# Start of an attention and expert kernel: loads in pieces, masks in fewer steps, extra transposes, a flag made on another engine

## The diff under test

Six things differ, all of them before or at the first batches.

1. The first 256 columns of q and k of pair 0 are loaded as pieces of their own, with a semaphore of their own, ahead of the rest.
2. The loads of the gate weights, the bias and the modality ids are issued by SyncE (SP), behind the loads of q, k and v, and no longer by ACT.
3. The mask takes two DVE operations for each tile shape once the limits are there, where it took three; one of the operations ahead of the limits differs as well.
4. The flag `near_i` is made by POOL, ahead of clearing `to_rows` and of the other constants, where DVE made it ahead of the masks.
5. The scores of batch 1 go to banks 4 to 7 and are made ahead of the branch on the flag; the scores of batch 2 wait for the masks of batch 0 alone and stand ahead of `turn_probs(0)`.
6. PE turns the identity into a bank that nobody reads: 14 times before the scores of batch 0, 12 times before those of batch 1, and 8 times before `turn_probs(0)`.

```diff
+        def score_bank(n, hd):
+            return (4, 7, 5, 6)[2 * n - 4 + hd] if n in (2, 3) else 2 * (n % 2) + hd
@@ SP
-            for g in range(2):
-                load_qk(g)
-                load_v(g)
+            FIRST = 2 * P
+            sp.dma_start(qT[0][:, 0:FIRST], q_t[0, :, 0:FIRST]).then_inc(qk_first, 16)
+            sp.dma_start(kT[0][:, 0:FIRST], k_t[0, :, 0:FIRST]).then_inc(qk_first, 16)
+            sp.dma_start(qT[0][:, FIRST:S], q_t[0, :, FIRST:S]).then_inc(qk_loaded[0], 16)
+            sp.dma_start(kT[0][:, FIRST:KW], k_t[0, :, FIRST:KW]).then_inc(qk_loaded[0], 16)
+            load_v(0)
+            load_qk(1)
+            load_v(1)
+            sp.wait_ge(to_rows_cleared, 1)
+            for hd in range(2):
+                sp.dma_start(to_rows[D * hd:D * hd + D, :, 2 * D + E * hd:2 * D + E * hd + E],
+                             w_gate.rearrange("(a b d) e -> b d a e", b=2, d=D)[hd, :, :, :]).then_inc(gate_w_loaded, 16)
+            sp.dma_start(bias_in[:, :, :], ...).then_inc(consts_loaded, 16)
+            sp.dma_start(mod_i[:, :, :]...).then_inc(consts_loaded, 16)
@@ POOL, after own_block
+            pool.wait_ge(bounds_made, 1)
+            pool.tensor_scalar(fits[:, 0:1], bounds[:, 0:1], float(SK), None, ALU.is_le)
+            pool.tensor_scalar(fits[:, 1:2], bounds[:, 1:2], float(P + 1), None, ALU.is_le)
+            step(pool.tensor_scalar(fits[:, 2:3], bounds[:, 1:2], 1.0, None, ALU.is_ge))
+            step(pool.tensor_tensor(fits[:, 0:1], fits[:, 0:1], fits[:, 1:2], ALU.mult))
+            step(pool.tensor_tensor(fits[:, 0:1], fits[:, 0:1], fits[:, 2:3], ALU.mult))
+            pool.tensor_copy(near_i[:, :], fits[:, 0:1]).then_inc(near_ready, 1)
             step(pool.memset(to_rows[:, :, :], 0.0))
             pool.sem_inc(to_rows_cleared, 1)
@@ PE
             def scores(k):
                 if k >= 2:
-                    pe.wait_ge(masked_ready, 4 * (k - 1) + 4)
+                    pe.wait_ge(masked_ready, 4 if k == 2 else 4 * k)
...
-                    if t == 0:
+                    if n == 0:
+                        pe.wait_ge(qk_first, 32)
+                    if n == 2 or t == 0 and g:
                         pe.wait_ge(qk_loaded[g % 2], 32 * (g // 2) + 32)
...
+            def keep_warm(count, at):
+                for _ in range(count):
+                    pe.transpose(bank[at][:, 3 * P:4 * P], ident[:, :], ident[:, :])
+
             pe.wait_ge(ident_made, 1)
+            keep_warm(14, 6)
             scores(0)
+            keep_warm(12, 6)
+            scores(1)
             pe.wait_ge(near_ready, 1)
...
             with pe.If(near > 0):
-                pe.wait_ge(masked_ready, 4)
-                scores(1)
+                scores(2)
+                pe.wait_ge(masked_ready, 6)
+                keep_warm(8, 4)
+                pe.wait_ge(masked_ready, 8)
                 turn_probs(0)
-                scores(2)
                 pe.wait_ge(gate_w_loaded, 32)
                 pe.wait_ge(consts_made, 1)
@@ ACT
-            act.wait_ge(to_rows_cleared, 1)
-            for hd in range(2):
-                act.dma_start(to_rows[...], w_gate...).then_inc(gate_w_loaded, 16)
-            act.dma_start(bias_in[...], ...).then_inc(consts_loaded, 16)
-            act.dma_start(mod_i[...], ...).then_inc(consts_loaded, 16)
@@ DVE
                 step(dve.tensor_scalar(rel[:, t, 0:n], key_at[:, t, 0:n], -1.0, query_at[:, t:t + 1], ALU.mult, ALU.add))
-                step(dve.tensor_scalar(kept[:, t, 0:n], rel[:, t, 0:n], 0.0, None, ALU.is_ge))
+                step(dve.scalar_tensor_tensor(rel[:, t, 0:n], rel[:, t, 0:n], -1.0e6, rel[:, t, 0:n], ALU.mult, ALU.max))
 
             def make_mask(t):
-                step(dve.scalar_tensor_tensor(kept[:, t, 0:n], rel[:, t, 0:n], bounds[:, 1:2], kept[:, t, 0:n], ALU.is_lt, ALU.mult))
-                step(dve.scalar_tensor_tensor(kept[:, t, 0:n], key_at[:, t, 0:n], bounds[:, 0:1], kept[:, t, 0:n], ALU.is_lt, ALU.max))
-                step(dve.tensor_scalar(masks[:, t, 0:n], kept[:, t, 0:n], -NEG, NEG, ALU.mult, ALU.add))
+                step(dve.tensor_scalar(kept[:, t, 0:n], rel[:, t, 0:n], bounds[:, 1:2], NEG, ALU.is_ge, ALU.mult))
+                step(dve.scalar_tensor_tensor(masks[:, t, 0:n], key_at[:, t, 0:n], bounds[:, 0:1], kept[:, t, 0:n], ALU.is_ge, ALU.mult))
...
-            step(dve.tensor_scalar(fits[:, 0:1], bounds[:, 0:1], float(SK), None, ALU.is_le))
-            step(dve.tensor_scalar(fits[:, 1:2], bounds[:, 1:2], float(P + 1), None, ALU.is_le))
-            step(dve.tensor_scalar(fits[:, 2:3], bounds[:, 1:2], 1.0, None, ALU.is_ge))
-            step(dve.tensor_reduce(fits[:, 0:1], fits[:, :], AX.X, ALU.min))
-            dve.tensor_copy(near_i[:, :], fits[:, 0:1]).then_inc(near_ready, 1)
+            dve.sem_inc(bounds_made, 1)
 
             make_mask(0)
             make_mask(1)
```

More of the change, by code:

```diff
@@ L243, in build_program @@
         qk_loaded = [sem(f"qk_loaded{i}") for i in range(2)]
-        qk_free = sem("qk_free")
+        qk_free, qk_first = sem("qk_free"), sem("qk_first")
+        bounds_made = sem("bounds_made")
         v_loaded = [sem(f"v_loaded{i}") for i in range(2)]
@@ L327, in load_v @@
                 sp.dma_start(v_sink[g % 2][:, :], v_s[g, :, :]).then_inc(v_loaded[g % 2], 16)
-            for g in range(2):
-                load_qk(g)
-                load_v(g)
+            FIRST = 2 * P
[10 more added lines that the diff above has]
+                             w_gate.rearrange("(a b d) e -> b d a e", b=2, d=D)[hd, :, :, :]).then_inc(gate_w_loaded, 16)
+            sp.dma_start(bias_in[:, :, :], modality_bias.rearrange("(o m) e -> o m e", o=1)
+                          .broadcast_to([P, 2, E])).then_inc(consts_loaded, 16)
+            sp.dma_start(mod_i[:, :, :].rearrange("p t w -> p (t w)"), mod_t.bitcast(I32)).then_inc(consts_loaded, 16)
             def rows(w):
@@ L567, in scores @@
                         rows = slice(D * hd, D * hd + D)
-                        pe.matmul(bank[2 * (n % 2) + hd][:, 0:win_of(t)], qT[g % 2][rows, t * P:(t + 1) * P],
+                        pe.matmul(bank[score_bank(n, hd)][:, 0:win_of(t)], qT[g % 2][rows, t * P:(t + 1) * P],
                                   kT[g % 2][rows, win_at(t):win_at(t) + win_of(t)], start=True, stop=True
@@ L1162, in causal, with mask @@
                 step(dve.tensor_scalar(rel[:, t, 0:n], key_at[:, t, 0:n], -1.0, query_at[:, t:t + 1], ALU.mult, ALU.add))
-                step(dve.tensor_scalar(kept[:, t, 0:n], rel[:, t, 0:n], 0.0, None, ALU.is_ge))
+                step(dve.scalar_tensor_tensor(rel[:, t, 0:n], rel[:, t, 0:n], -1.0e6, rel[:, t, 0:n], ALU.mult, ALU.max))
             def make_mask(t):
                 n = win_of(t)
-                step(dve.scalar_tensor_tensor(kept[:, t, 0:n], rel[:, t, 0:n], bounds[:, 1:2], kept[:, t, 0:n], ALU.is_lt, ALU.mult))
-                step(dve.scalar_tensor_tensor(kept[:, t, 0:n], key_at[:, t, 0:n], bounds[:, 0:1], kept[:, t, 0:n], ALU.is_lt, ALU.max))
-                step(dve.tensor_scalar(masks[:, t, 0:n], kept[:, t, 0:n], -NEG, NEG, ALU.mult, ALU.add))
-            def mask(k):
-                for n in (2 * k, 2 * k + 1):
+                step(dve.tensor_scalar(kept[:, t, 0:n], rel[:, t, 0:n], bounds[:, 1:2], NEG, ALU.is_ge, ALU.mult))
+                step(dve.scalar_tensor_tensor(masks[:, t, 0:n], key_at[:, t, 0:n], bounds[:, 0:1], kept[:, t, 0:n], ALU.is_ge, ALU.mult))
+            def mask(k, units=2):
+                for n in (2 * k, 2 * k + 1)[-units:]:
                     t = n % QT
@@ L1179, in mask @@
                         dve.tensor_tensor_reduce(
-                            out=masked[n % 2][:, hd, 0:win_of(t)], in0=bank[2 * (n % 2) + hd][:, 0:win_of(t)],
+                            out=masked[n % 2][:, hd, 0:win_of(t)], in0=bank[score_bank(n, hd)][:, 0:win_of(t)],
                             in1=masks[:, min(t, 2), 0:win_of(t)], scale=-SCALE, scalar=3.0e38, op0=ALU.add, op1=ALU.min,
```

## What the kernel has to compute

```python
def _attn_ref(q, k, v, n_sink, window):          # q, k, v: 4 x 8 x 768 x 64; n_sink 4, window 128
    scores = scale * np.matmul(q, k.transpose(0, 1, 3, 2))
    rel = pos[:, None] - pos[None, :]
    keep = (pos[None, :] < n_sink) | ((rel >= 0) & (rel < window))
    scores = np.where(keep, scores, -1e9)
    a = np.exp(scores - np.max(scores, axis=-1, keepdims=True))
    a = a / (np.sum(a, axis=-1, keepdims=True) + 1e-09)
    return np.matmul(a, v)

def _moe_ref(x, modality_id, w_gate, modality_bias, w1, w2):   # x: 3072 x 512, 8 experts, F = 1024
    logits = x @ w_gate + modality_bias[modality_id]
    e_idx = np.argmax(logits, axis=1)
    ...
    for e in range(E):
        mask = e_idx == e
        h = np.maximum(x[mask] @ w1[e], 0.0)
        out[mask] = gate_w[mask, None] * (h @ w2[e])

def _moe2_ref(x, w1, w2, w3, w_out):             # 512 -> 768 -> 512
    return np.maximum(np.maximum(x @ w1, x @ w2), x @ w3) @ w_out
```

## Baseline

| | value |
|---|---|
| time, median of 3 runs | 951.82 us (950.67 to 952.88) |
| profiled execution: its own time | 952.68 us |
| profiled execution: span of the core | 951.1 us |
| PE busy | 918.1 us (97%) |
| DVE / ACT / POOL busy | 383.8 / 309.8 / 136.8 us |
| granted TensorE clock, mean | 0.993 |
| chain that ended last | PE 91%, DMA 4%, DVE 2%, issue 1%, POOL 1% |
| PE busy from 0 to 8 us / 8 to 12 / 12 to 16 / 16 to 20 / 20 to 24 / 24 to 30 | 0.63 / 1.03 / 3.78 / 3.62 / 3.47 / 6.00 us |
| PE busy from 40 to 80 us | 39.98 us |

### One profiled run, no edit

The page is one execution under the profiler, slowest core; times in us unless marked ns, Lnnn a source line. Parts: engine busy times, 40 slices in busy tenths (PEclk is TensorE's granted clock), DMA queues, the critical chain, the costliest instruction groups (busy, mean ns, idle before and its releaser), DMA issues.

```text
span 951.1 us, 15323 instructions
## 1 busy us (share of the span) xinstructions
PE 918.1 (97%) x5140; PEld 748.1 (79%) x5140; DVE 383.8 (40%) x1176; ACT 309.8 (33%) x759; POOL 136.8 (14%) x228
## 2 busy tenths in 40 slices
PE   5999999969999999999999899999999999999996
PEld 3787878744788888888888788888888888888885
DVE  6778787847532224422225752123022122121220
ACT  5777777733311113311113631112112112112111
POOL 3112322223032222220001000100100100001001
PEclk9999999979999999999999999999999999999999
DMA  4455644364611113611111210201101000000001
GB/s 143 153 189 186 234 130 152 102 238 177 222 45 44 45 44 89 220 45 44 44 44 46 71 44 0 89 1 45 44 0 55 33 0 22 23 1 34 12 1 47
DMA packets 30702, 75.06 MB, mean 79 GB/s; under 512 B 4864, under 2 KB 6960, under 8 KB 30640
## 3 DMA queue, kind: packets, MB, share of 16 engines
q1 hardware_dynamic: 20096, 46.41, 14.9%
q0 software_dynamic: 8992, 26.80, 8.0%
q10 hardware_dynamic: 1552, 1.10, 0.4%
HBM read 52.77 MB, written 21.52 MB: 78 GB/s over the span
## 4 chain that ended last, share of the span: by engine, by line
PE 91%; DMA 4%; DVE 2%; issue 1%; POOL 1%; ACT 0%; POOLq 0%; DVEq 0%
PE bank L646 23%; PE bank L648 23%; PE bank L647 23%; PE bank L568 5%; PE bank L615 4%; PE bank L582 4%; PE bank L590 2%; PE bank L675 2%; PE bank L703 2%; DMA xr<-x_sorted 2%; PE bank L641 1%; PE bank L603 1%; PE bank L712 1%; PE bank L769 1%; DMA x_sorted<-x_rows,pos 1%
## 5 line engine op out<-in xcount | busy, mean ns | idle before, releaser
L648 PE MATMUL bank<-yT_hi,m_lo 128*128 128x512 f32 x432 | 168.2, 389 | 0.0
L647 PE MATMUL bank<-yT_lo,m_hi_b 128*128 128x512 f32 x288 | 112.1, 389 | 0.0
L646 PE MATMUL bank<-yT_hi,m_hi_b 128*128 128x512 f32 x288 | 112.1, 389 | 0.0
L1588 DVE TENSOR_TENSOR b_sb<-bank,a_sb 128x512 f32<-128x512 f32 x36 | 24.9, 691 | 192.5 <-PE bank L648 192.5
L648 PEld LDWEIGHTS bank<-yT_hi,m_lo 128*128 128x128 f32 x432 | 81.1, 188 | 16.9
L1076 ACT ACTIVATE gT_hi<-g_sb 128x512 fp32r<-128x512 f32 x36 | 22.8, 632 | 198.2 <-DVE g_sb L1591 198.2
L550 POOL DMA_INDIRECT out<-o_sb,marks_by_row x24 | 23.3, 972 | 382.8 <-ACT o_sb L1091 328.0
L646 PE MATMUL bank<-w_hi,xT_hi 128*128 128x512 f32 x192 | 76.3, 397 | 0.0
L646 PE MATMUL bank<-w_hi,hT_hi 128*128 128x512 f32 x192 | 76.0, 396 | 0.0
L648 PE MATMUL bank<-w_hi,xT_lo 128*128 128x512 f32 x192 | 75.0, 391 | 0.0
L648 PE MATMUL bank<-w_hi,hT_lo 128*128 128x512 f32 x192 | 74.9, 390 | 0.0
(11 more groups left out here) (227 smaller groups left out, 1571.4 us busy)
## 6 DMA issues: line engine op xcount, KB each, us to landing
w_sb<-in_moe_w SPq DMA_DIRECT2D x6, 2048.0 KB, 11.2
xr<-x_sorted POOLq DMA_DIRECT2D x28, 256.0 KB
y_dense<-y POOLq DMA_DIRECT2D x26, 256.0 KB, 2.4
kT<-in_k_t SPq DMA_DIRECT2D x16, 400.0 KB, 7.0
qT<-in_q_t SPq DMA_DIRECT2D x16, 384.0 KB, 5.7
v_in<-in_v_p SPq DMA_DIRECT2D x16, 384.0 KB, 3.0
yr<-y_dense SPq DMA_DIRECT2D x6, 1024.0 KB, 5.6
m_sb<-in_moe_w SPq DMA_DIRECT2D x6, 768.0 KB
```

The lines of the kernel that those rows point to most:

```text
L646: pe.matmul(psum, a_hi, b_hi, start=first, stop=False)
L647: pe.matmul(psum, a_hi, b_lo, start=False, stop=False)
L648: return pe.matmul(psum, a_lo, b_hi, start=False, stop=last)
L1588: dve.tensor_tensor(b_sb[:, f % 2, :], bank[b0 + 1][:, :], a_sb[:, f % 2, :], ALU.max).then_inc(b_kept, 1)
```

## Timing with the edit

The edit hardly moved the run time (-0.46%).

| | before | after |
|---|---|---|
| time, median of 5 runs each | 952.13 us (950.67 to 952.88) | 947.82 us (946.50 to 949.69) |
| ratio of the times | | 0.9954 (95% interval 0.9939 to 0.9970) |
| profiled execution: own time / span | 952.68 / 951.1 us | 948.35 / 946.6 us |
| PE busy from 0 to 8 us / 8 to 12 / 12 to 16 / 16 to 20 | 0.63 / 1.03 / 3.78 / 3.62 us | 6.19 / 3.21 / 2.66 / 3.98 us |
| DVE's first copy of `oT` starts at | 20.55 us | 16.24 us |

A forecast was written before the change was run, and what follows sets the result against it. A chain of latencies was to bound the kernel up to about 24 us, then PE without a gap. With `turn_probs(2)` moved from 20.84 to about 18.2 us, 951.8 minus 2.6 gave about 949.2 us, range 947.4 to 951.3 us.

The forecast's parts named there:

- one chain through DVE and ACT: Up to about 24 us: a chain of latencies, from the limits through DVE to first masked scores at 10.96 us.
- the first one: Limits to first masked scores: flag operations leave (0.9 us), one mask operation in three goes (0.8); batch 0 masked 1.7 earlier.
- The identity turns: PE before the first batches: they fill idle time only, make the first matmuls quicker, add nothing to the chain.
- The early scores: Batches 1 and 2: scores already there, so ACT's exponentials start near 12.1 and 15.0 us, 2.3 and 2.7 us earlier.
- The gate weights: Issued near 9.6 us, landing at 16; at 9 us or more to land, 953.2 us; slower by over 0.2%: 0.06.
- From the start to the end: From about 24 us on: PE is busy without a gap, so the start's saving reaches the end nearly whole.

## Afterwards

### Why the prediction was right

The forecast was 949.2 us, a gain of 2.6 us; measured were 947.82 us and 4.3. The direction was right, and so was the picture of the start as one chain through DVE and ACT, of which most reaches the end. The work that the forecast took off that chain was there, but it is less than half of what moved the chain. The size was short by 1.7 us, by terms that the sum did not have, and that the time lies within the stated range, 947.4 to 951.3 us, owes something to luck: measured again the changed kernel took 947.02 us.

**The main cause of the gain** is that the first masked scores come 3.76 us earlier (10.96 to 7.20 us). Three terms make it up:

- The limits `n_sink` and `window` land earlier: 1.66 us, by the start of their cast (6.12 to 4.46 us). The forecast had no such term. They are 2 KB on a queue of their own, but their 16-byte packets share the time with the rows of q and k. With rows of 1024 bytes in front they landed after 3.3 us, with rows of 3072 after 5.0. With q and k loaded whole again, and all else changed, the limits landed after 5.0 us, the first masked scores came at 8.83 us, and the kernel took 949.96 us.
- The cast of the limits takes 0.17 us and not 0.80: 0.63 us. Not in the forecast either. POOL was clearing constants beside it; in the changed kernel POOL waits for the bounds at that time. With q and k loaded whole the cast starts as late as before, at 6.10 us, but POOL waits, and it takes 0.17 us. With the flag on DVE and POOL running beside DVE, a mask operation took 0.95 us where the changed kernel has 0.36, and the first masked scores came at 9.13 us; with the flag on DVE and POOL waiting they came at 8.11.
- DVE does less between the bounds and the first masked scores: 1.48 us (3.25 to 1.77 us). The forecast said 1.7, 0.9 for the flag and 0.8 for the masks; the masks give 0.69 (2.31 to 1.62 us) and the flag the rest. With the flag put back on DVE the first masked scores came 0.91 us later, with masks of three operations 1.1 us later, some of it a hold.

**The step that was off** is therefore the first one: it took the arrival of the limits, and the time of each operation, as fixed, and counted only operations removed. The forecast had the first masked scores near 9.3 us; they came at 7.20, and that gap of 2.1 us is the whole gap further on: ACT's exponentials of batch 1 at 10.29 us (forecast 12.1), of batch 2 at 13.04 (15.0), the turns behind them at 16.15 (18.2). From the masks on, the lengths came out right, but in part by luck, as the next point shows.

**The identity turns** were said to fill idle time and add nothing to the chain beyond quicker first matmuls. That was wrong. Without them the first masked scores stay at 7.18 us, but the first copy of `oT` comes at 18.34 us and not at 16.24, the last at 198.24 and not at 196.19, and the time is 948.71 us: half of what the start gains hangs on them. In the kernel before, PE had reached its higher clock by itself when the turns of batch 1 came, at 17.57 us, and eight of them took 1.07 us; the change pulls the same turns to 13.4 us, where without identity turns they took 1.94. The forecast used durations read at 17.57 us and later for work that it moved to an earlier time, and they held there only because of the identity turns.

**The early scores** of batch 1 were named as what lets the exponentials start early. With the identity turns in place they were not needed: with those scores and batch 2's put back behind the branch the first copy of `oT` came at 16.27 us and the time was 947.58 us. In the kernel before, too, the masks of batch 1 started right after the third mask (13.29 plus 0.30, then 13.64 us), not after the scores. Those of batch 2 did wait for scores there, 1.61 us until 16.89; PE made them behind turns at its lower clock. What the early scores would be worth without the identity turns is not shown.

**The gate weights** were the risk: POOL clears their tile later, and they were to take 6.5 us to land, or 9. They took 2.7 us, and PE's turns of batch 1 waited for ACT (1.3 us) and not for them. The later they were issued, the sooner they landed: issued at 5.04 us in the kernel before they took 6.5 us, at 6.25 with the flag on DVE 4.7, at 8.05 in the changed kernel 2.7. That the loads of q, k and v ahead of them are the reason is likely and not shown.

**From the start to the end** the forecast had PE busy without a gap from about 24 us, so that nearly all would be kept. What the turns of batch 2 and the second copy of `oT` had won, 4.69 us, had become 4.28 at the last copy: two pauses of DVE of about 0.35 us, near 112 and 135 us, reach PE in the changed kernel and not in the kernel before. With masks of three operations they are off the chain, and of the 1.34 us that this kernel is late at the first copy 0.78 are left at the last one; what the pauses are stays open. Behind the attention the time scatters by itself: from the last copy of `oT` to the end, the profiled executions of all these kernels took 748.3 to 751.1 us. Two executions of the changed kernel, alike to 0.02 us in every copy of `oT` until 196.2 us, ended at 946.6 and 944.8 us, with PE's clock at half for 10.2 and 6.8 us around a wait for data. That scatter is larger than most single parts of the change. The flag on DVE costs 1.0 us at the first copy of `oT`, 0.3 us at the last, and did not show in the median (947.63 us). How much each part is worth at the end of the kernel therefore rests on the traces, one of each kernel, and is not shown by times alone. What decides between 10.2 and 6.8 us stays open.

### What to carry to other kernels

Where a small transfer starts the chain, look at what moves beside it, on any queue: smaller rows in the first large transfer brought it 1.7 us forward. Before counting operations on VectorE, look at what GpSimd does at the same time, and let GpSimd pause while the chain is on VectorE; a removed overlap may be worth as much as removed work. When work moves to an earlier time, price its matmuls at the clock that TensorE has there, not at the one it has where the work stood. Follow a gain through the whole pipeline, at more than one place: here 4.3 us at the first copy, 4.8 us in the middle and 4.3 us at the end are three different sums.

### What the runs showed of the hardware

- One-source operations of VectorE stretch beside a memset or iota of GpSimd: 0.17 to 0.80 us (cast), 0.36 to 0.95 (256 columns), 0.23 to 0.89 (128 columns). A `scalar_tensor_tensor` of 128 columns took 0.35 us alone, 0.35 beside GpSimd's affine selects in the kernel with the flag on DVE, and 0.44 beside a select and iotas in the kernel before with the pieces.
- The same third mask costs 0.88 us on VectorE (two operations) and 2.9 us on GpSimd (three).
- TensorE: eight turns of 128x128 took 1.94 us ahead of the first record of the full clock and 1.06 us behind it.
- DVE paused twice for about 0.35 us in the middle of the attention, at the same places in the six traces with the same DVE instructions, and not on the chain in the others.
- From the end of the flag's last operation to ACT's first exponential behind the branch it took 0.9 us in each of three kernels (7.46 to 8.36, 6.82 to 7.73, 6.72 to 7.61 us). In the changed kernel the first masked scores are there at 7.50 us, so it is the flag that sets ACT's start.
